# A 384-byte filler behind the masks, and half of the last unit's stores issued by ScalarE

### What is the reference?

```python
def _attn_ref(q, k, v, f_logit):              # each (4, 8, 768, 48)
    f = 1.0 / (1.0 + np.exp(-f_logit))
    for t in range(S):
        state = f[:, :, t, :, None] * state + np.einsum('bhd,bhe->bhde', k[:, :, t], v[:, :, t])
        y[:, :, t] = np.einsum('bhd,bhde->bhe', q[:, :, t], state)

def _moe_ref(x, w_in, w_out):                 # x (3072, 384), w_in (384, 2048)
    h = x @ w_in
    g = np.where(h >= 1, h, np.where(h <= -1, 0.0, (h + 1) ** 2 / 4.0))
    return g @ w_out

def _moe2_ref(x, w1, w2, w3, w_out):          # w1, w2 (384, 1024), w3 (1024, 1024)
    a = x @ w1
    b = x @ w2
    h = a * b @ w3
    return h @ w_out
```

### What does the change do?

A tile `masks_rest` of 384 bytes in each partition is placed behind `masks` (128 bytes in each partition). Nothing reads or writes it; every buffer placed after it, and whatever lies over those buffers, moves by 384 bytes. In the last unit of the second part, SyncE issues only the stores of side 0, and ScalarE those of side 1: tile by tile, between and behind its own copies of the even tiles.

```diff
         masks = place("masks", [P, HALF], I32)
+        place("masks_rest", [P, P - HALF], I32)
 
         f_raw = place("f_raw", [P, ROWS])
...
+    def store_tile(eng, t, side):
+        eng.dma_start(rows_of(GROUPS - 1, side)[t * CHUNK:(t + 1) * CHUNK, :],
+                      os_[side * CHUNK:(side + 1) * CHUNK, (GROUPS - 1) % 2, t]).then_inc(tile_stored, 16)
+
...
         def store_tiles():
             for t in range(TILES):
                 sp.wait_ge(tile_saved[t % 2], t // 2 + 1)
-                for side in range(SIDES):
-                    sp.dma_start(rows_of(GROUPS - 1, side)[t * CHUNK:(t + 1) * CHUNK, :],
-                                 os_[side * CHUNK:(side + 1) * CHUNK, (GROUPS - 1) % 2, t]).then_inc(tile_stored, 16)
+                store_tile(sp, t, 0)
...
+        def store_second_side(t):
+            act.wait_ge(tile_saved[t % 2], t // 2 + 1)
+            store_tile(act, t, 1)
+
         def save_even():
             act.wait_ge(stored[(GROUPS - 1) % 2], 16 * SIDES * ((GROUPS - 1) // 2))
             for t in range(0, TILES, 2):
                 act.wait_ge(tile_mm, t + 1)
                 nc.scalar.activation(os_[:, (GROUPS - 1) % 2, t], acc[t][:, 0:DM], ACT.Copy).then_inc(tile_saved[t % 2], 1)
+                if t:
+                    store_second_side(t - 1)
+                store_second_side(t)
+            store_second_side(TILES - 1)
```

### What does the profiler show before the change?

One profiled execution on the slowest core, in us unless ns is written; L12 is line 12 of the kernel. 1 busy time (PEld: TensorE's weight loads), 2 busy tenths in 40 slices (PEclk: granted clock), 3 DMA queues, 4 the chain that ended last, 5 costly groups with the idle time before them and its releaser, 6 DMA issues.

```text
span 951.1 us, 19770 instructions
## 1 busy us (share of the span) xinstructions
PE 894.9 (94%) x8468; PEld 758.7 (80%) x8468; DVE 481.2 (51%) x754; ACT 398.8 (42%) x724; POOL 52.9 (6%) x54
## 2 busy tenths in 40 slices
PE   5876888799999999999999999999999999999997
PEld 5876776677888887788778888888888888888886
DVE  4869644894679459746956443462312222212121
ACT  2442365436653663556365545662222222222211
POOL 1002100120012001100210000000000000000000
PEclk8878987999999999999999999999999999999999
DMA  9825164107110630261031004211020202010101
GB/s 225 196 70 181 47 168 85 17 2 107 55 32 14 108 73 1 42 117 35 2 53 40 2 2 172 94 34 67 1 67 0 67 1 67 1 34 1 34 1 33
DMA packets 75367, 55.78 MB, mean 59 GB/s; under 512 B 55056, under 2 KB 63760, under 8 KB 74768
## 3 DMA queue, kind: packets, MB, share of 16 engines
q1 hardware_dynamic: 74128, 51.24, 22.7%
q10 hardware_dynamic: 1152, 3.28, 1.3%
HBM read 41.81 MB, written 12.68 MB: 57 GB/s over the span
## 4 chain that ended last, share of the span: by engine, by line
PE 68%; DVE 9%; issue 3%; ACT 1%; DVEq 0%
PE bank L1445 11%; PE bank L1444 11%; PE bank L1443 11%; PE bank L1187 10%; PE bank L1189 10%; PE bank L1188 10%; PE bank L1121 2%; DVE leaf_scores L931 2%; PE bank L1103 1%; DVE gated L1035 1%; DVE y_rows L1024 1%; DVE state L1013 1%; DVE g_lo L520 1%; DVE products L463 1%; PE bank L1155 1%
## 5 line engine op out<-in xcount | busy, mean ns | idle before, releaser
L1413 DVE TENSOR_TENSOR product<-bank,a_copy 128x512 f32<-128x512 f32 x48 | 33.2, 692 | 226.0 <-PE bank L1445 226.0
L1187 PE MATMUL bank<-x_hi,w_in_hi 128*128 128x512 f32 x288 | 117.3, 407 | 1.8 <-DVE x_lo L1029 1.6
L1187 PE MATMUL bank<-g_hi,w_out_hi 128*128 128x512 f32 x288 | 118.0, 410 | 0.0
L1189 PE MATMUL bank<-g_hi,w_out_lo 128*128 128x512 f32 x288 | 113.8, 395 | 0.0
L1188 PE MATMUL bank<-g_lo,w_out_hi 128*128 128x512 f32 x288 | 113.7, 395 | 0.0
L1443 PE MATMUL bank<-y_hi,w_hi 128*128 128x512 f32 x288 | 113.7, 395 | 0.0
L1444 PE MATMUL bank<-y_lo,w_hi 128*128 128x512 f32 x288 | 113.6, 395 | 0.0
L1445 PE MATMUL bank<-y_hi,w_lo 128*128 128x512 f32 x288 | 113.6, 394 | 0.0
L1188 PE MATMUL bank<-x_lo,w_in_hi 128*128 128x512 f32 x288 | 113.6, 394 | 0.0
L1189 PE MATMUL bank<-x_hi,w_in_lo 128*128 128x512 f32 x288 | 113.4, 394 | 0.0
L810 ACT ACTIVATE g_hi<-gated 128x512 fp32r<-128x512 f32 x96 | 60.9, 634 | 119.6 <-DVE gated L1035 119.5
(11 more groups left out here) (129 smaller groups left out, 1473.8 us busy)
## 6 DMA issues: line engine op xcount, KB each, us to landing
v_rows<-in_v_dram SPq DMA_DIRECT2D x96, 48.0 KB, 2.3
middle<-middle_out SPq DMA_DIRECT2D x6, 768.0 KB, 3.8
f_raw<-in_f_logit_dram SPq DMA_DIRECT2D x44, 96.0 KB, 3.5
kq_raw<-in_k_dram SPq DMA_DIRECT2D x40, 96.0 KB, 4.7
kq_raw<-in_q_dram SPq DMA_DIRECT2D x40, 96.0 KB, 3.2
out_dram<-out_rows SPq DMA_DIRECT2D x10, 384.0 KB, 4.1
w_in_raw<-in_moe_w_in_dram SPq DMA_DIRECT2D x3, 1024.0 KB, 6.9
w_out_raw<-in_moe_w_out_dram SPq DMA_DIRECT2D x4, 768.0 KB, 7.7
```

The costliest lines, as they stand in the source:

```text
L1187: nc.tensor.matmul(o, w[0], b[0], start=first, stop=False)
L1189: return nc.tensor.matmul(o, w[1], b[0], start=False, stop=last_)
L1413: nc.vector.tensor_tensor(pf[:, f % RING], b_bank[f % 2][:, 0:GROUP], af[:, f % 2], ALU.mult)\
```

### What were the times without the change?

| what | value |
|---|---|
| median of 3 runs | 953.76 us (952.39 to 954.95) |
| the profiled execution | time 952.85 us, span 951.1 us |
| TensorE matmul busy | 894.9 us (94% of the span) |
| TensorE weight load busy | 758.7 us (80%) |
| VectorE busy | 481.2 us (51%) |
| ScalarE busy | 398.8 us (42%) |
| GpSimd busy | 52.9 us (6%) |
| DMA | 55.78 MB, mean 59 GB/s |

### Faster or slower?

The kernel now needs 0.53% less time.

The changed kernel takes 948.18 us (median of 20 runs, 946.96 to 953.83), against 953.73 us before (20 runs, 951.36 to 957.5). The ratio is 0.9947, with a 95% interval of 0.9935 to 0.996: 5.0 us less, give or take 1.2 (the two medians differ by 5.6). The profiled execution has a span of 946.5 us, before 951.1 us. The runs of one kernel spread with the clock that TensorE was granted: of the changed kernel, the five at 0.973 of the full clock took 947.0 to 948.2 us, the three slowest, at 0.966 to 0.968, took 952.9 to 953.8 us.

The account below looks back on a forecast made before the run. TensorE was taken to bound the kernel until its last matmul, then one queue of stores. Issue saved 2.1 us, slower landings returned 0.2, the filler counted 0: 1.9 us less, 951.9 us, range 949.0 to 954.0.

Parts of the forecast that it names:

- the filler: The 384 unused bytes behind `masks`, moving the attention's buffers and second-part weights: put at 0, give or take 1 us.
- What bounds the kernel: Whole span: TensorE, at work in 94% of it, until its last matmul, then one queue of stores, 5.5 of 951.1 us.
- no time hangs on an address there: From 600 us on: no profile row shows a time depending on an address, so moved buffers cost 0.
- The stores: Kernel's end: four of SyncE's eight issues go to ScalarE; last start moves from 948.4 to 946.3, 1.9 us net.
- slower landings: Last stores: twice the bytes in flight, so 0.2 us is added back to the 2.1 us saved.
- The second copy of ScalarE: Kernel's end: the copy of tile 2 slips behind ScalarE's first issue, from 944.50 to about 944.65, ending at 945.15.
- The rival: First 200 us: moved buffers slow loads or vector operations by 1%, 2 us and more, ending at 954.2; slower chance 0.07.

### Why was the prediction wrong?

**The main cause.** The prediction took 1.9 us off the time before and said 951.9 us; 948.2 were measured. The kernel gained more than forecast because the filler, which the prediction put at 0, give or take 1 us, shortens the matmuls of the second part by 4.3 us: with the filler alone, the second part took 297.9 us in place of 302.2. The filler brings the two SBUF operands of each matmul, the weights that are loaded and the moving operand that is streamed past them, to a distance of 0 modulo 256 bytes, where it was 128; that shortens the pitch, the time from the start of one matmul to that of the next, from 232.6 to 228.3 ns for those of 512 columns. The cause was shown from both sides: with `w1` and `w2` alone put back by 384 bytes, the second part took 301.2 us, and with y alone of the matmuls' operands moved by 128 bytes in the kernel before, it took 299.0.

**What bounds the kernel: right, but read one step too far.** The prediction had TensorE as the bound up to the last matmul. It went on from "busy without a gap from 600 us on" to "no time hangs on an address there". A busy share of 100% says that the engine never waited for another engine; it doesn't say that each instruction ran at its best pace. This was the step that failed. The kernel before held the evidence. In its first part the same 512-column matmul starts every 227 ns (605.71 to 609.34 us is 16 of them), with operands at a distance of 0:

```profile
605.71 0.39 PE L1187 MATMUL bank<-x_hi,w_in_hi 128*128 128x512 f32 x1
605.94 0.39 PE L1188 MATMUL bank<-x_lo,w_in_hi 128*128 128x512 f32 x1
...
609.34 0.39 PE L1188 MATMUL bank<-g_lo,w_out_hi 128*128 128x512 f32 x1
```

In its second part it starts every 232 ns (849.61 to 851.93 us is 10 of them):

```profile
849.61 0.39 PE L1443 MATMUL bank<-y_hi,w_hi 128*128 128x512 f32 x1
849.84 0.39 PE L1444 MATMUL bank<-y_lo,w_hi 128*128 128x512 f32 x1
...
851.93 0.40 PE L1444 MATMUL bank<-y_lo,w_hi 128*128 128x512 f32 x1
```

After the change that stretch runs at the pace of the first part (849.67 to 851.94 us, 10 again):

```profile
849.67 0.39 PE L1454 MATMUL bank<-y_hi,w_hi 128*128 128x512 f32 x1
849.90 0.39 PE L1455 MATMUL bank<-y_lo,w_hi 128*128 128x512 f32 x1
...
851.94 0.39 PE L1455 MATMUL bank<-y_lo,w_hi 128*128 128x512 f32 x1
```

The same shape at two paces, both at the full granted clock and with TensorE always busy, could have been asked about; 5 ns times the 864 matmuls of `w1` and `w2` is 4 us. The column of durations hardly shows it (393 against 389 ns at the median, and the ends are modelled); the starts do.

**Not other engines, not the attention.** The pitch before was the same within 0.1 ns where VectorE or ScalarE worked beside the matmul and where neither did, so they don't account for it. The attention's buffers moved too, but stayed moved when `w1` and `w2` were put back, and the second part lost 3.4 of its 4.3 us.

**The stores: right.** The prediction had 2.1 us less of issue, 0.2 us given back by slower landings and 1.9 us in sum. Measured: the last issue starts 1.5 us after the last matmul's start in place of 3.8, the landing takes 2.4 us at the median in place of 2.2, and the end is 2.0 us nearer. With the stores split and no filler, the end came 4.4 us after the last matmul's start in place of 6.5, and the kernel took 951.6 us against 954.2 beside it (0.1 to 0.5% less; the forecast was 0.2%). The second copy of ScalarE slipped behind its first issue by 0.1 us, as foretold. The Trainium skill, "DMA: Bandwidth & Descriptors", section "Issuing engines are not separate DMA queues", says that issuing from several engines saves only the sequencer's time of issue, which it calls usually small relative to the DMA itself. The trace agrees that issue time is what was saved, and shows a case where it isn't small: the eight issues stood in a row on SyncE from 944.0 to 949.0 us, 3.4 us past the end of the last copy, against 2.2 us for a landing.

**The rival: neither shown nor excluded.** The prediction feared that moved buffers slow the first 200 us by 1%, 2 us. The second part was entered at 642.4 us before and at 644.2 after, but at 644.1 with the stores alone, which moves nothing, and at 641.0 with a filler of 128 bytes; one trace of each can't tell a shift of 1 to 2 us in the first part from its spread. The two gains sum to 6.3 us, and the medians differ by 5.6, with an interval of about 3.8 to 6.2. So 0.1 to 2.5 us of the gains don't show in the times, and whether the first part gives them back is left open.

### What carries over to other kernels?

Where a stretch is bound by TensorE, read the pitch of its matmuls from their start times and compare it with the same shape elsewhere in the trace: a busy share of 100% hid a loss of 2% here. Where buffers are placed by hand, try weights and moving operand at a distance that is a multiple of 256 bytes: here, for float32r operands, one odd tile of 128 bytes between them, a mask, cost 4.3 us, and a filler of 128 bytes gave it back. Other remainders than 0 and 128 were not tried. The stores at the end of this kernel were limited by their issue by one engine; split over two, they ended 2.0 us sooner, though the second engine had a copy of its own to do between them.

### What did the runs show of the hardware?

Two operands of a matmul 128 bytes apart modulo 256 lengthened the 512-column pitch from 228.3 to 232.6 ns, and the 384-column one from 175.0 to 176.1. Neither layout gives an even pitch. In the slow one the 512-column matmuls follow one another in 228 to 241 ns, in a pattern that comes back every seven matmuls, 232.5 ns in the mean. In the fast one they follow one another in 226 or 227 ns, except the first nine behind each switch from `w_joined` back to `w1`, which take 224 to 236 and 231.2 in the mean (232.8 in the slow layout). So the steady gain is nearly 6 ns, and the mean over all shows 4.3 because 315 of the 864 matmuls stand right behind a switch. That looks like two streams of reads that get into and out of step, but no run shows what they share, nor what the switch does. The Trainium skill, "SBUF — State Buffer", section "Who interferes with whom", gives TensorE two independent read ports for the two operands and has it never wait on anyone. No run here shows the ports; but what the section would lead one to expect, a pace that doesn't depend on where the operands lie, is not what was measured: moving y alone by 128 bytes shortened the second part by 3.2 us. The measurement decides.

The effect repeats to the last digit: three kernels at 128 throughout gave 302.2 us, and three at 0 gave 297.9, while the executions as a whole spread by 3 us and more. A difference that the medians could hardly tell was read from one trace each.
